# Last turns and first expert tiles of an attention, MLP and routed-expert kernel: routing steps and weight splits dealt anew, and a third place for expert weights

**Trace summary.** How to read it: one execution, slowest core, us unless ns; L and a number is a source line. 1 busy time by engine, 2 the same in 40 slices (tenths; PEclk the granted TensorE clock), 3 DMA queues, 4 the chain that set the end, 5 groups by cost and what they waited for, 6 DMA issues and landing times.

```text
span 920.1 us, 27913 instructions
## 1 busy us (share of the span) xinstructions
PE 786.1 (85%) x10878; PEld 633.8 (69%) x10879; DVE 661.2 (72%) x1331; ACT 496.9 (54%) x1104; POOL 416.8 (45%) x500
## 2 busy tenths in 40 slices
PE   0123589999989999999999999999889889999986
PEld 0122577787868777788778788878657757778864
DVE  5368878888878888788878887865657684463382
ACT  4535455767666666567665766555345461441261
POOL 4313162636263545445453625343242665565563
PEclk9985579999999999999999999999999999999998
DMA  9893677687786687766877676433805576164100
GB/s 240 119 233 54 115 130 109 134 133 142 120 154 127 116 149 117 149 119 120 118 144 137 114 139 119 91 71 72 292 18 183 183 259 211 40 229 132 42 17 16
DMA packets 357259, 119.73 MB, mean 130 GB/s; under 512 B 330434, under 2 KB 348404, under 8 KB 356768
## 3 DMA queue, kind: packets, MB, share of 16 engines
q1 hardware_dynamic: 351424, 104.33, 55.5%
q0 software_dynamic: 3232, 7.64, 2.5%
q10 hardware_dynamic: 2496, 6.29, 1.9%
HBM read 63.53 MB, written 21.25 MB: 92 GB/s over the span
## 4 chain that ended last, share of the span: by engine, by line
PE 36%; DVE 17%; DMA 12%; SPq 11%; issue 10%; ACT 8%; POOL 3%; DVEq 1%; POOLq 0%; ACTq 0%
PE b_h L726 8%; PE b_acc L832 8%; PE b_acc L739 7%; PE b_h L819 6%; PE b_ch L664 3%; DVE stage L1432 3%; SPq L484 3%; DMA operands<-operands 2%; DVE inv L1362 2%; SPq L496 2%; DVE inv L1368 2%; DMA t_dram<-inv 2%; DMA operands<-nq 2%; DMA out_dram<-y,id_out 2%; ACT operands L932 2%
## 5 line engine op out<-in xcount | busy, mean ns | idle before, releaser
L1833 POOL TENSOR_TENSOR stage<-stage 128x256 f16<-128x256 f32 x192 | 142.3, 742 | 252.7 <-ACT stage L932 251.7
L726 PE MATMUL b_h<-stage,wt 128*128 128x256 f16 x1728 | 224.2, 276 | 7.6 <-DVE stage L1295 7.6
L739 PE MATMUL b_acc<-wt,stage 128*128 128x384 f16 x1152 | 219.4, 327 | 3.0 <-POOL stage L1833 2.1
L726 PEld LDWEIGHTS b_h<-stage,wt 128*128 128x128 f16 x1728 | 160.0, 99 | 28.6 <-DVE stage L1295 9.0
L739 PEld LDWEIGHTS b_acc<-wt,stage 128*128 128x128 f16 x1152 | 107.1, 98 | 57.7 <-POOL stage L1833 4.7
L932 ACT ACTIVATE stage<-stage 128x256 f16<-128x256 f32 x192 | 80.0, 416 | 108.8 <-DVE stage L1432 107.8
L832 PE MATMUL b_acc<-wt,operands 128*128 128x384 f16 x576 | 103.2, 330 | 11.0 <-DVE operands L1472 11.0
L1432 DVE SCALAR_TENSOR_TENSOR stage<-b_h,stage 128x256 f32<-128x256 f32 x192 | 80.6, 420 | 39.4 <-ACT stage L1043 37.7
L819 PEld LDWEIGHTS b_h<-y,wt 128*128 128x128 f16 x1728 | 99.2, 99 | 6.7 <-issue 4.6
L819 PE MATMUL b_h<-y,wt 128*128 128x128 f16 x1728 | 102.0, 221 | 1.8 <-DVE y L1295 1.5
L1823 POOL TENSOR_TENSOR operands<-masked,operands 128x512 f16<-128x512 f32 x48 | 57.9, 1207 | 74.3 <-ACT operands L932 74.3
(11 more groups left out here) (208 smaller groups left out, 1246.2 us busy)
## 6 DMA issues: line engine op xcount, KB each, us to landing
operands<-in_moe_w_dram SPq DMA_DIRECT2D x18, 1536.0 KB, 7.9
a_sys<-a_dram SPq DMA_DIRECT2D x24, 256.0 KB, 4.4
kc<-operands SPq DMA_DIRECT2D x22, 256.0 KB, 4.1
natq<-in_q_dram SPq DMA_DIRECT2D x24, 192.0 KB, 4.2
raw_v<-in_v_dram SPq DMA_DIRECT2D x24, 192.0 KB, 4.2
stage<-y SPq DMA_DIRECT2D x96, 48.0 KB, 2.0
x_dram<-stage SPq DMA_DIRECT2D x24, 192.0 KB, 3.2
out_dram<-stage SPq DMA_DIRECT2D x24, 192.0 KB, 3.3
```

What stands on the lines that cost most here:

```text
L726: mm = pe.matmul(b_h[f % 2][:, 0:GT], wt[0][:, a, d * FF + f * P:d * FF + (f + 1) * P], xT[:, g % 2, b, d, :], start=(i == 0), stop=(i == ...
L739: mm = pe.matmul(b_acc[w][:, 0:DM], g16[:, f % 4, a, w * P:(w + 1) * P], wt[1][:, b, f * DM:(f + 1) * DM], start=(f == 0 and (a, b) == PAR ...
L1833: pool.tensor_tensor(g16[:, f % 4, LO, :], g32[:, f % 4, :], g16[:, f % 4, HI, :], ALU.subtract).then_inc(g_lo, 1)
```

**Timings so far.**

| | before |
|---|---|
| median of 3 | 914.21 us (913.92 to 915.82) |
| profiled execution | 921.86 us, span 920.1 us |
| PE busy | 786.1 us, 85% of the span |
| PEld busy | 633.8 us, 69% |
| DVE busy | 661.2 us, 72% |
| ACT busy | 496.9 us, 54% |
| POOL busy | 416.8 us, 45% |
| chain that ended last | PE 36%, DVE 17%, DMA 12%, SP's queue 11%, issue 10%, ACT 8%, POOL 3% |

**Reference program.**

```
for t in range(S):
    y[:, :, t] = einsum('bhd,bhde->bhe', q[:, :, t], state)
    v_old = einsum('bhde,bhd->bhe', state, kt)
    state = state + bt * einsum('bhd,bhe->bhde', kt, vt - v_old)
x = y reshaped to (3072, 384)
h = x @ w_in                      # 384 -> 2048
x = maximum(0.01 * h, h) @ w_out  # 2048 -> 384
live = x @ w_skip > 0
e_idx = argmax(x[live] @ w_gate)  # one of 8 experts
out[live] = x + prob[e_idx] * (maximum(x @ w1[e], 0) @ w2[e])   # 384 -> 1024 -> 384
out[not live] = x
```

**Patch.**

- The routing of the first batch is spread: counts of ranks move from slot 8 to slot 7 of turn G-1, the seat numbers stay in slot 8 as a function of their own, the search for the star moves to slot 9, and the seats are written four a slot from slot 11 instead of three a slot from slot 9. The second batch moves by one or two slots in turn G.
- The star's weights are split in eighths (slots 0, 1, 4, 5, 8, 9, 10 of turn G and one after it) instead of quarters (slots 0, 4, 8 and one after), the low part one slot behind the high part.
- The zeros and the loads of expert 0's weights are issued in turn G-1 ahead of the copy of the attention's output, not behind it.
- Expert 1's weights are split into the MLP's staging buffer, which is out of use by then: three quarters in the star's last tile and one in expert 0's first. Expert 2's are split two quarters in expert 0's first tile and two in expert 1's. From expert 2 on, the deal is as it was.

```diff
+        ew = [wt[0], wt[1], stage[:].bitcast(F16).rearrange("p (l x) -> p l x", l=2)]
+        HALF = QW // 2
+        def slot(e):
+            return (0, 2)[e] if e < 2 else (e + 1) % 2
+        FIRST_AT = (0, 1, 4, 5, 8, 9, 10)
...
             def turn(g):
                 if is_group(g) and is_group(g + 1):
                     load_v(g + 1)
+                if g == G - 1:
+                    x2_zeros()
+                    sp.wait_ge(z_done, 2 * G)
+                    load_w1(0, 0)
+                    load_w2(0, 0)
...
                 if is_group(g):
                     y_out(g)
                 if g == G - 1:
-                    x2_zeros()
                     first_weights()
...
-                    if (g, f) in ((G - 1, 7), (G, 5)):
+                    if (g, f) in ((G - 1, 6), (G, 6)):
                         ranks(g - G + 1)
-                    if (g, f) == (G, 6):
+                    if (g, f) == (G, 8):
                         transpose_x(0)
...
             def first_split_hi(k):
-                act.wait_ge((w1_loaded, w2_loaded)[k // 2][1], 16)
-                act.wait_ge(acc_done, FT * (G - 1) + 4 * k + 4)
-                copy(wt[1][:, HI, k * QW:(k + 1) * QW], stages[1][:, k * QW:(k + 1) * QW], W1S[k]).then_inc(ew_hi, 1)
+                act.wait_ge((w1_loaded, w2_loaded)[k // 4][1], 16)
+                act.wait_ge(acc_done, FT * (G - 1) + 2 * k + 2)
+                copy(ew[1][:, HI, k * HALF:(k + 1) * HALF], stages[1][:, k * HALF:(k + 1) * HALF], W1S[k // 2]
+                     ).then_inc(ew_hi, 1)
...
-            for t in range(3, FIRST):
-                relu(t, 0)
-                relu(t, 1)
-                tile_in(t + 1)
+            act.wait_ge(list_done, 1)
+            act.wait_ge(x2_stored, 64 * G)
+            split_hi(1, 1, 2, 0)
+            relu(3, 0)
+            split_hi(1, 1, 2, 1)
+            relu(3, 1)
+            split_hi(1, 1, 2, 2)
+            tile_in(FIRST)
...
+            expert(0, ((1, 1, 2, 3), None, (2, 0, 1, 0), (2, 0, 1, 1)))
+            expert(1, (None, (2, 0, 1, 2), None, (2, 0, 1, 3)))
+            with act.Fori(1, E // 2) as e2:
...
-                    if g == G and f in (0, 4, 8):
-                        first_split_lo(f // 4)
-                    if (g, f) == (G, 1):
+                    if g == G and f == 10:
+                        tile_in(0)
+                    if g == G and f - 1 in FIRST_AT:
+                        first_split_lo(FIRST_AT.index(f - 1))
+                    if (g, f) == (G, 2):
                         first_ids()
...
-                    if (g, f) in ((G - 1, 8), (G, 6)):
+                    if (g, f) in ((G - 1, 7), (G, 7)):
                         route_prob(g - G + 1)
+                    if (g, f) in ((G - 1, 7), (G, 8)):
                         route_rank(g - G + 1)
-                    if (g, f) == (G - 1, 8):
+                    if (g, f) in ((G - 1, 8), (G, 8)):
+                        route_seat(g - G + 1)
+                    if (g, f) == (G - 1, 9):
                         route_star()
                     if (g, f) == (G - 1, 10):
                         route_first()
-                    if g == G - 1 and f >= 9:
-                        seats(3 * (f - 9), min(3 * (f - 8), NT - 2 * TT))
+                    if g == G - 1 and f >= 11:
+                        seats(4 * (f - 11), 4 * (f - 10))
...
             tile_out(2)
-            split_lo(0, 0, 3)
-            for t in range(3, FIRST):
+            split_lo(0, 0, 0, 3)
+            hidden_low(3, 0)
+            split_lo(1, 1, 2, 0)
+            hidden_low(3, 1)
+            split_lo(1, 1, 2, 1)
+            tile_in(FIRST)
+            tile_out(3)
+            split_lo(1, 1, 2, 2)
```

More of the change, by code:

```diff
@@ L601, in _ @@
             probs_out(2)
-            sp.wait_ge(ew_ready, 2)
+            sp.wait_ge(ew_ready, 4)
             load_w1(1, 1)
-            sp.wait_ge(ew_ready, 4)
+            sp.wait_ge(ew_ready, 8)
             load_w2(1, 1)
@@ L607, in _ @@
                 for i in range(2):
-                    sp.wait_ge(ew_ready, 4 * (2 * e2 + i - 1) + 2)
+                    sp.wait_ge(ew_ready, 4 * (2 * e2 + i) + 2)
                     settled()
                     load_w1(2 * e2 + i, i)
-                    sp.wait_ge(ew_ready, 4 * (2 * e2 + i - 1) + 4)
+                    sp.wait_ge(ew_ready, 4 * (2 * e2 + i) + 4)
                     settled()
@@ L831, in expert_down @@
                         w0 = W1C + (4 * half + f) * DM
-                        mm = pe.matmul(b_acc[0][:, 0:DM], e16[:, half, a, f * P:(f + 1) * P], wt[i][:, b, w0:w0 + DM],
+                        mm = pe.matmul(b_acc[0][:, 0:DM], e16[:, half, a, f * P:(f + 1) * P], ew[i][:, b, w0:w0 + DM],
                                        start=(half == 0 and f == 0 and (a, b) == PARTS[0]), stop=last)
@@ L839, in first_tile @@
                 if t == 0:
-                    pe.wait_ge(ew_ready, 2)
+                    pe.wait_ge(ew_ready, 4)
                     pe.wait_ge(g_ready, FT * G)
@@ L849, in first_tile @@
                     gate_s(G - 1, 1)
-                    pe.wait_ge(ew_ready, 3)
+                    pe.wait_ge(ew_ready, 6)
                 pe.wait_ge(yo_ready, 1 + t)
@@ L853, in first_tile @@
                 if t == 0:
-                    pe.wait_ge(ew_ready, 4)
+                    pe.wait_ge(ew_ready, 8)
                     pe.wait_ge(tr_free, tr_at["g", G - 1, 0])
@@ L919, in _, with expert @@
             pe.wait_ge(tiles_ready, 1)
-            with pe.Fori(0, E // 2) as e2:
-                for i in range(2):
[L922 to L927, removed]
+            def expert(e, i):
+                n = pe.value_load(tile_n[0:1, 0, ds(e, 1)], min_val=1, max_val=NT)
+                before = pe.value_load(tile_n[0:1, 1, ds(e, 1)], min_val=0, max_val=FIRST + MAXT)
+                pe.wait_ge(ew_ready, 4 * e + 10)
+                pe.sem_inc(pe_waited, 1)
+                with pe.Fori(0, n) as j:
+                    expert_tile(before + j, i, 4 * e + 12)
+            for e in range(2):
+                expert(e, slot(e))
+            with pe.Fori(1, E // 2) as e2:
+                for i in range(2):
+                    expert(2 * e2 + i, slot(2 + i))
         @block.scalar
@@ L1087, in _, with split_hi @@
             W1S = (E1_S, E1_S, E2_S, E2_S)
-            def split_hi(e, i, k):
+            def split_hi(e, i, to, k):
                 if k == 0:
@@ L1143, in turn @@
                         {2: scan_z2, 3: scan_u2, 4: scan_y, 5: scan_s}[f](g, 0)
-                    if g == G and f in (0, 4, 8):
-                        first_split_hi(f // 4)
-                    if g == G and f == 7:
+                    if g == G and f == 9:
                         tile_in(0)
+                    if g == G and f in FIRST_AT:
+                        first_split_hi(FIRST_AT.index(f))
                     if scan and f == 1:
@@ L1163, in turn @@
                         seed(g + 2)
-                    if (g, f) in ((G - 1, 6), (G, 3)):
+                    if (g, f) in ((G - 1, 6), (G, 5)):
                         exponents(g - G + 1)
@@ L1223, in _, with tile @@
                 turn(g)
+            def tile(t, q=(None, None, None, None)):
+                if q[0]:
+                    split_hi(*q[0])
+                if q[1]:
+                    split_hi(*q[1])
+                relu(t, 0)
+                if q[2]:
+                    split_hi(*q[2])
+                relu(t, 1)
+                if q[3]:
+                    split_hi(*q[3])
+                tile_in(t + 1)
             def list_rows(q):
@@ L1233, in _ @@
             act.wait_ge(h_done, FT * G)
-            split_hi(0, 0, 0)
+            split_hi(0, 0, 0, 0)
             exponents(2)
             tile_in(1)
-            split_hi(0, 0, 1)
+            split_hi(0, 0, 0, 1)
             relu(1, 0)
-            split_hi(0, 0, 2)
+            split_hi(0, 0, 0, 2)
             relu(1, 1)
@@ L1245, in _ @@
             relu(2, 0)
-            split_hi(0, 0, 3)
+            split_hi(0, 0, 0, 3)
             relu(2, 1)
             tile_in(3)
-            for t in range(3, FIRST):
-                relu(t, 0)
-                relu(t, 1)
-                tile_in(t + 1)
[L1254 to L1264, removed]
@@ L1266, in _, with expert @@
-            act.wait_ge(tiles_ready, 1)
-            with act.Fori(0, E // 2) as e2:
+            act.wait_ge(list_done, 1)
[6 more added lines that the diff above has]
+            tile_in(FIRST)
+            act.wait_ge(tiles_ready, 1)
+            def expert(e, q, last=None):
+                n = act.value_load(tile_n[0:1, 0, ds(e, 1)], min_val=1, max_val=NT)
+                before = act.value_load(tile_n[0:1, 1, ds(e, 1)], min_val=0, max_val=FIRST + MAXT)
+                act.wait_ge(eh_done, 1 + 2 * before)
+                act.sem_inc(act_waited, 1)
+                if last is None:
+                    tile(before, q)
+                else:
```

(78 more changed lines are left out.)

16 lines of the change are left out of this document (5 added, 11 removed).

**Predicted.** PE should never stop but waits for short operations behind long DVE and ACT blocks. Gains 3.5 + 3.5 + 3 - 0.5 = 9.5 us from 914.2 give 904.7, stated as 905.5 us; range 900.5 to 911, chance 0.90 faster.

**After the run.** The edit saved 1.3% of the run time.

The changed kernel took 901.15 us in the median (four runs, 900.29 to 906.8), the kernel before 914.28 us beside it (913.92 to 915.82): a ratio of 0.9866, with a 95% interval of 0.9825 to 0.9908. That is 13.1 us, and 8.4 to 16.0 us by the interval. The profiled execution took 901.27 us with a span of 899.5 us.

The account below looks back on a forecast made before the run.

Parts of the forecast that it names:

- Routing in turn G-1: Turn G-1: spreading ranks and star search over three slots removes most of PE's 3.7 us wait and lowered clock; 3.5 us gained.
- Splits in turn G: Turn G: eighths, low part one slot on, mostly remove PE's 2.1 and 1.6 us waits and some lowered clock; 3.5 us.
- First experts: First tiles of experts 0, 1, 2: fewer low splits per tile save a third of 9.2 us waits, 3 us, less 0.5.
- cost of 0.5 us: Star's last tile: 0.5 us given back from the first experts' 3 us gain.
- Early loads: Loading expert 0's weights earlier only fills idle DMA time; worth nothing by itself.
- feared delay of the attention's last output: SP's queue: expert 0's loads delay that output and, with splits in star's last tile, stop PE longer; about 918 us, slower 0.05.
- The discount: Whole kernel: 905.5 us said instead of the summed 904.7 us, as one stall removed often uncovers another behind it.

**Why the prediction was right, and where its sizes were off.**

The main cause of the gain: TensorE stood still, and twice was then granted half its clock, because the short operations that feed it queued behind long blocks of other work on VectorE and ScalarE, and the change spreads or cuts three such blocks. With all three put back together the kernel took 283.09 us from slot 2 of turn G-1 to its end, against 272.80 us changed and 285.22 us before: 10.3 of the 12.4 us gained there. The prediction named this cause and these three places, and forecast 905.5 us; the measured median was 901.15 us, a gain of 13.1 us where it had 8.7. Each of its three terms was too small, so no error hid another. The amount of work did not fall (VectorE was busy for 664.0 us, after 661.2 us before).

**Routing in turn G-1: forecast 3.5 us, measured 3.94.** The ranks and the search for the most frequent expert stood in one slot on VectorE, and PE waited 3.7 us for a low half behind them and then ran at half clock. With the routing alone put back, this stretch took 21.38 us against 17.55 us changed and 21.49 us before, and the wait of 3.7 us returned. The term was 0.4 us too small. The wait fell to 1.0 us, which is 2.7 us gained, and the low clock behind it, which the prediction put at 1 us from one row, cost about 1.3 us by two rows (0.67 granted in 648 to 650 us, 0.50 in 650 to 652); both were gained whole, 4.0 us by this estimate. The routing's operations are many and short. In the timeline of the kernel before, ScalarE's high half of an operand was done at 643.87 us, and VectorE wrote the low half that needs it only at 648.37 us; the search for the star, from 646.38 us, ran in between:

```profile
643.40 0.47 ACT L932 ACTIVATE stage<-b_ch 128x384 f16<-128x384 f32 x1
...
646.38 0.17 DVE L1608 TENSOR_REDUCE spare<-b_gr 128x1 f32<-128x8 f32 x1
...
648.37 0.55 DVE L1295 SCALAR_TENSOR_TENSOR stage<-b_ch,stage 128x384 f16<-128x384 f32 x1
```

In the changed kernel the search begins only at 638.56 us, after the two operations at 637.75 and 638.23 us that PE and ScalarE wait for:

```profile
635.25 0.66 DVE L1630 TENSOR_REDUCE kc<-masked 128x20 f32<-128x480 f32 x1
...
637.75 0.56 DVE L1323 SCALAR_TENSOR_TENSOR stage<-b_ch,stage 128x384 f16<-128x384 f32 x1 [0.42 <-ACT stage L948]
638.23 0.41 DVE L1460 SCALAR_TENSOR_TENSOR stage<-b_h,stage 128x256 f32<-128x256 f32 x1
638.56 0.15 DVE L1642 TENSOR_REDUCE spare<-b_gr 128x1 f32<-128x8 f32 x1
```

In the kernel before, VectorE kept to the order of its program with the low half's operand ready for 4.5 us. The Trainium skill (Perfetto Trace Analysis, Tensor Engine Instruction (MATMUL, LD_WEIGHTS)) calls ACT, DVE and GpSimd strict in their order; the trace agrees for VectorE.

**Splits in turn G: forecast 3.5 us, measured 4.83.** This term was mis-sized most, by 1.3 us. With the quarters put back alone the stretch took 43.72 us instead of 39.89; with only the other steps of turn G put back in their old slots (gather, transposes, routing of the second batch) it took 41.40. The prediction took its 3.5 us from PE's two waits, 2.1 and 1.6 us, and a part of the low clock behind them, and gave the later slots no price of their own. In turn G these two waits fell by 3.1 us, to 0.6 us and nothing. The clock, 0.71 in 688 to 692 us and 0.74 in 692 to 694 us before, cost about 1.4 us by these rows and is 1.00 in the answering 672 to 676 us. Together that is 4.5 of the 4.83 us. Which edit brought the clock back is not shown: with the quarters alone or the slots alone put back it stayed at 1.00, so their 3.83 and 1.51 us are not the low clock. In both the time goes with PE's wait for the low hidden values, 3.1 and 1.9 us against 0.6 us; the wait of 1.6 us for the gathered tile returned in neither, so by these traces either part is enough to remove it.

**First experts: forecast 2.5 us net, measured 3.34.** PE's waits for the low half of the hidden values fell from 9.2 to 5.8 us, close to the third that the prediction took. Its cost of 0.5 us was placed wrongly. The star's last tile, which now holds three splits of expert 1's weights, took 9.54 us from end to end against 9.93 before; it is expert 0's tile behind it that lost, 10.80 us against 9.89. The changed kernel's timeline there shows how:

```profile
714.79 3.42 DVE L1323 SCALAR_TENSOR_TENSOR stage<-operands,stage 128x1536 f16<-128x1536 f32 x2
...
718.13 1.28 DVE L1500 SCALAR_TENSOR_TENSOR operands<-b_h,operands 128x512 f16<-128x512 f32 x2
...
718.87 1.46 PE L843 MATMUL b_acc<-wt,operands 128*128 128x384 f16 x4 [2.37 <-DVE operands L1500]
```

Two low splits, the last of the star's last tile and the first of expert 0's, run back to back for 3.42 us, and PE waits 2.37 us for the low half behind them. Then it is granted only 0.68 and 0.50 of its clock from 718 to 722 us. In two kernels with the same wait of 2.4 us, the one with the routing put back and the one with the early loads put back, the clock stayed at 1.00, and this tile took 10.10 and 10.15 us instead of 10.80: so about 0.7 us of it is the clock, and whether the clock falls behind such a wait differs from trace to trace. The next three tiles pay it back: 8.68, 10.12 and 9.07 us against 11.16, 11.55 and 9.91. With the deal put back alone the ten tiles took 94.95 us, which gives 2.19 of the 3.34 us to the deal. The other 1.15 us were not traced to a part. Kernels that keep the deal took 92.31 and 92.44 us there where the clock stayed full, and 92.76 to 93.16 us where it fell; the kernels before, changed, and with the deal put back all have such a fall, so it does not explain the 1.15 us, and the kernel before has one trace.

**Early loads: forecast nothing, measured nothing.** With them alone put back the three stretches took 17.42, 39.90 and 92.31 us, all within 0.5 us of the changed kernel. The feared delay of the attention's last output did not come either: the output's first transfer was issued 0.49 us after ScalarE had written it, in both kernels (631.62 after 631.13 us before, 623.44 after 622.95 us changed), and turn G-1 behind it is 3.94 us shorter.

**The discount.** The prediction took off 0.8 us because a removed stall often uncovers another. This step failed. With the routing, the quarters and the deal put back together the loss was 10.29 us, and the single losses add up to 3.88 + 4.54 + 2.34 = 10.76 us. The 0.5 us between them is less than the 0.9 us by which tiles 2 to 11 scatter, so no overlap of the three is shown, and the whole gain, 12.42 us, was larger than the undiscounted sum of 9.5 us. A likely reason, argued and not tested, is that TensorE had caught up again between the three places. The stretches give 12.42 of the 13.1 us between the medians; the rest is within the scatter of the part ahead of them.

**What to carry to other kernels.**

Where an engine that feeds TensorE also does rare, long jobs, the length of the longest uninterrupted block counts, not its busy share: cut the block until one piece fits in the slack of the pipeline, and put its second half on the next engine one slot later. Stalls that lie apart in time can be priced one by one from PE's waits plus the clock lost behind them: here the waits fell by 8.9 us and the lost clock by an estimated 2.8 us (1.34 + 1.42), 11.7 against 12.42 us gained. Read the clock in the rows on both sides of the lowest one, too. That cutting blocks pays was shown here for eighths against quarters together with the low part one slot later; the two were not tested apart. When single runs scatter as much as the effect, measure between two marks in the trace that both kernels share.

**What the runs showed of the hardware.**

The first two thirds of the program scatter far more than the part studied. The same code up to slot 2 of turn G-1 ended at 625.16 us with the quarters put back, 626.70 us in the changed kernel, 632.07 us with the early loads put back, 633.65 us with turn G's slots put back and 634.88 us before, while the stretches behind it repeated to a few tenths. It arises early: the last three groups of the attention ahead of the mark took 137.0 to 137.1 us in each of these five traces, from one group's output to that of the third behind it. The scatter is the likely reason why the medians of the kernels with one part put back lie 3 to 5 us above 901.15 us plus what their stretches lost (7 us in the one run with turn G's slots put back), but only the profiled executions show it. With the early loads put back the median was 905.78 us, and the code behind the mark took 0.37 us less than in the changed kernel. The changed kernel itself was timed in four runs only, so its 901.15 us can lie on the fast side of this scatter. What sets the scatter was not studied.

GpSimd's gathers still hold up its other work in turn G. The input of a hidden value's low half was ready at 667.99 us (ScalarE's high half, 0.42 us from 667.57), but GpSimd first issued a gather, its indirect DMA of 1.03 us at 669.07 us in the changed kernel's chain of waits. Two hidden values were then written one after the other:

```profile
669.07 1.03 POOL natq L1902
670.13 1.30 POOL stage L1875 x2
```

The switch of ScalarE's function to the exponents cost only its load in these two traces. In the changed kernel's timeline the load for the exponents starts at 630.88 us, right behind a copy that ended at 630.87, and the first exponents start at 632.18:

```profile
630.88 1.28 ACT L1187 ACT_TABLE_LOAD   x1
632.18 0.34 ACT L1187 ACTIVATE ga<-ga 128x160 f32<-128x160 f32 x1
```

That is 1.31 us from the copy's end to the exponents, and the same in the kernel before (638.92 to 640.23 us). The Trainium skill (ScalarE: Activation LUTs, What ACT_TABLE_LOAD costs) adds a drain of 1.38 us to the load of 1.283 us; the load's length agrees with this trace, the drain does not show in it.
